# Attention scores as three products on half of the array's rows in place of four on all of them

**Trace summary.** The page is one execution under the profiler, slowest core; times in us unless marked ns, Lnnn a source line. Parts: engine busy times, 40 slices in busy tenths (PEclk is TensorE's granted clock), DMA queues, the critical chain, the costliest instruction groups (busy, mean ns, idle before and its releaser), DMA issues.

```text
span 1110.0 us, 18336 instructions
## 1 busy us (share of the span) xinstructions
PE 1082.8 (98%) x5912; PEld 959.8 (86%) x5912; DVE 723.2 (65%) x1781; ACT 776.6 (70%) x1370; POOL 676.3 (61%) x831
## 2 busy tenths in 40 slices
PE   6997999999999999999999999999999999999998
PEld 4876998999988888888888888888888888899998
DVE  5995877878486878673767776755566766333332
ACT  5886887988586878783868777765666766455543
POOL 3556776777666666665566666664655554466564
PEclk9998999999999999999999999999999999999999
DMA  4223444344534443345343343344343222344442
GB/s 132 67 65 101 140 144 127 117 146 135 161 113 128 122 120 111 109 119 149 95 132 110 111 122 111 115 139 114 109 119 100 83 76 76 106 141 123 125 131 87
DMA packets 76847, 128.61 MB, mean 116 GB/s; under 512 B 8656, under 2 KB 26064, under 8 KB 76752
## 3 DMA queue, kind: packets, MB, share of 16 engines
q1 hardware_dynamic: 76320, 127.04, 39.6%
q10 hardware_dynamic: 432, 0.39, 0.2%
HBM read 122.68 MB, written 4.72 MB: 115 GB/s over the span
## 4 chain that ended last, share of the span: by engine, by line
PE 88%; DVE 6%; ACT 3%; issue 2%; DMA 1%; POOL 0%; ACTq 0%; DVEq 0%; POOLq 0%
PE bank L810 23%; PE bank L812 23%; PE bank L811 23%; PE scores L780 7%; PE turned L792 5%; PE pv L804 3%; PE pv L805 3%; DVE top L614 2%; PE turned L790 1%; DVE prob L627 1%; ACT prob L493 1%; DVE p_lo L644 1%; PE pv L802 1%; DMA tau_in<-tau 1%; DVE p_hi L649 0%
## 5 line engine op out<-in xcount | busy, mean ns | idle before, releaser
L410 POOL TENSOR_TENSOR w_lo<-w_raw,w_hi 128x512 fp32r<-128x512 f32 x320 | 413.9, 1300 | 173.3 <-ACT w_hi L487 168.9
L487 ACT ACTIVATE w_hi<-w_raw 128x512 fp32r<-128x512 f32 x320 | 199.6, 624 | 63.6 <-PE bank L812 63.5
L810 PE MATMUL bank<-x_hi,w_hi 128*128 128x512 f32 (+1 forms) x640 | 241.1, 377 | 1.8 <-DVE g_lo L683 1.2
L810 PE MATMUL bank<-g_hi,w_hi 128*128 128x512 f32 (+1 forms) x640 | 238.1, 372 | 1.1 <-DVE g_lo L683 1.0
L812 PE MATMUL bank<-x_hi,w_lo 128*128 128x512 f32 (+1 forms) x640 | 236.9, 370 | 0.0
L811 PE MATMUL bank<-x_lo,w_hi 128*128 128x512 f32 (+1 forms) x640 | 236.8, 370 | 0.0
L812 PE MATMUL bank<-g_hi,w_lo 128*128 128x512 f32 (+1 forms) x640 | 235.8, 368 | 0.0
L811 PE MATMUL bank<-g_lo,w_hi 128*128 128x512 f32 (+1 forms) x640 | 235.6, 368 | 0.0
L493 ACT ACTIVATE prob<-scores,edge 128x576 f32<-128x576 f32 x132 | 98.1, 743 | 118.9 <-DVE edge L620 118.5
L614 DVE TENSOR_REDUCE top<-scores 128x1 f32<-128x576 f32 x132 | 99.9, 757 | 92.9 <-PE scores L780 92.2
L509 ACT ACTIVATE p_hi<-turned 128x640 fp32r<-128x640 f32 x144 | 101.4, 704 | 55.7 <-PE turned L792 55.1
(11 more groups left out here) (69 smaller groups left out, 1685.7 us busy)
## 6 DMA issues: line engine op xcount, KB each, us to landing
w_raw<-weights SPq DMA_DIRECT2D x320, 256.0 KB, 2.7
k_raw<-k_in SPq DMA_DIRECT2D x64, 288.0 KB, 2.8
v_raw<-v_in SPq DMA_DIRECT2D x64, 160.0 KB, 2.6
yT<-y_out SPq DMA_DIRECT2D x12, 256.0 KB, 3.2
q_raw<-q_in SPq DMA_DIRECT2D x14, 192.0 KB, 2.9
q_raw<-q_in SPq DMA_DIRECT2D x16, 160.0 KB, 2.9
q_raw<-q_in SPq DMA_DIRECT2D x16, 128.0 KB, 2.8
q_raw<-q_in SPq DMA_DIRECT2D x16, 96.0 KB, 2.7
```

The source lines that it names most:

```text
L410: nc.gpsimd.tensor_tensor(w_lo[:, slot], w_raw[:, slot], f32(w_hi[:, slot]), ALU.subtract).then_inc(w_lo_ready, 1)
L487: nc.scalar.activation(w_hi[:, slot], w_raw[:, slot], ACT.Copy).then_inc(w_hi_ready, 1)
L810: nc.tensor.matmul(out, w_hi[:, slot, i], moving_hi, start=first, stop=False)
```

**Old kernel.**

| | before |
|---|---|
| time, median of 3 | 1110.7 us (1110.43 to 1111.66) |
| the profiled execution: its time, its span | 1111.76 us, 1110.0 us |
| TensorE products: busy, share, count | 1082.8 us, 98%, 5912 |
| TensorE weight loads: busy, share | 959.8 us, 86% |
| VectorE, ScalarE, GpSimd busy | 723.2, 776.6, 676.3 us |
| granted TensorE clock, mean | 0.997 |

**Computes.**

```python
scores = (1.0 / np.sqrt(64)) * np.matmul(q, k.transpose(0, 1, 3, 2))     # (4, 8, 576, 576)
thresh = np.max(scores, axis=-1, keepdims=True) - tau
scores = np.where(scores >= thresh, scores, -1e9)
attn = np.exp(scores - np.max(scores, axis=-1, keepdims=True))
attn = attn / (np.sum(attn, axis=-1, keepdims=True) + 1e-09)
x = heads_side_by_side(np.matmul(attn, v))                               # (2304, 512)
h = x @ w_in                                                             # (2304, 2048)
x = (h * np.clip(h + 3.0, 0.0, 6.0) / 6.0) @ w_out
r = np.maximum(x @ w_in2, 0.0)
y = (r * r) @ w_out2
```

**Patch.**

`q_st` becomes two tiles, `q_hi` and `q_lo`, each with a head's 64 rows twice. The first 288 keys are multiplied on rows 0 to 63 and the last 288 on rows 64 to 127, each by three products (hi·hi, lo·hi, hi·lo) of 64 rows; the two halves alternate. The product of the two lower parts is left out. GpSimd's subtraction for the lower part of q covers 128 rows in place of 64. `SPAN`, the length of the rows that hold queries and probabilities, goes from 512 to 384; the longest stretch of queries is 384.

```diff
-SPAN = 512
+SPAN = 384
...
-        q_st = [sb(f"q_st{x}", [P, SPAN + REM], F32R) for x in range(2)]
+        q_hi = [sb(f"q_hi{x}", [P, SPAN + REM], F32R) for x in range(2)]
+        q_lo = [sb(f"q_lo{x}", [P, SPAN + REM], F32R) for x in range(2)]
...
-                rows = q_st[x][D:P, q_slots(h)]
                 pool.wait_ge(q_hi_ready, h + 1)
                 pool.wait_ge(k_lo_ready, h)
-                nc.gpsimd.tensor_tensor(rows, q_raw[x][D:P, 0:JOBS[h // 2].length], f32(rows),
-                                        ALU.subtract).then_inc(q_lo_ready, 1)
+                nc.gpsimd.tensor_tensor(q_lo[x][:, q_slots(h)], q_raw[x][:, 0:JOBS[h // 2].length],
+                                        f32(q_hi[x][:, q_slots(h)]), ALU.subtract).then_inc(q_lo_ready, 1)
...
-                for i, (x, k) in enumerate([(x, k) for k in (k_hi, k_lo) for x in heads]):
-                    if t == 0 and i == 1:
+                products = [(x, q, k) for q, k in ((q_hi, k_hi), (q_lo, k_hi), (q_hi, k_lo)) for x in heads]
+                for i, (x, q, k) in enumerate(products):
+                    if t == 0 and i == 2:
                         pe.wait_ge(first_lo, 2)
                     for half in range(2):
-                        last = nc.tensor.matmul(scores_of(t)[:, half], q_st[x][:, tile_columns(t, x)],
-                                                k[:, x, half * HALF:half * HALF + HALF],
-                                                start=(i == 0), stop=(i == 2 * len(heads) - 1))
+                        rows = slice(half * D, half * D + D)
+                        last = nc.tensor.matmul(scores_of(t)[:, half], q[x][rows, tile_columns(t, x)],
+                                                k[rows, x, half * HALF:half * HALF + HALF],
+                                                start=(i == 0), stop=(i == len(products) - 1))
                 last.then_inc(scores_ready, 1)
```

More of the change, by code:

```diff
@@ L469, in upper_qk @@
                 act.wait_ge(q_loaded[x], 16 * (h // 2) + 16)
-                nc.scalar.activation(q_st[x][:, q_slots(h)], q_raw[x][:, 0:job.length],
+                nc.scalar.activation(q_hi[x][:, q_slots(h)], q_raw[x][:, 0:job.length],
                                      ACT.Copy).then_inc(q_hi_ready, 1)
@@ L548, in _ @@
                     act.dma_start(tau_in[:], tau.partition_broadcast(P)).then_inc(tau_loaded, 16)
-            act.wait_ge(consts, 6)
+            act.wait_ge(consts, 8)
             nc.scalar.activation(act_t[:, 0, 0:1], half_col[:], ACT.Exp)
@@ L599, in _ @@
         def _(dve):
-            nc.vector.memset(q_st[0][:, SPAN:SPAN + REM].bitcast(F32), 0.0).then_inc(consts, 1)
-            nc.vector.memset(q_st[1][:, 0:REM].bitcast(F32), 0.0).then_inc(consts, 1)
+            for part in (q_hi, q_lo):
+                nc.vector.memset(part[0][:, SPAN:SPAN + REM].bitcast(F32), 0.0).then_inc(consts, 1)
+                nc.vector.memset(part[1][:, 0:REM].bitcast(F32), 0.0).then_inc(consts, 1)
             nc.vector.memset(half_col[:], 0.5).then_inc(consts, 1)
@@ L606, in _ @@
             nc.vector.tensor_scalar(lag[:], tau_in[:], 1.0 / SCALE, None, ALU.mult).then_inc(consts, 1)
-            dve.wait_ge(consts, 6)
+            dve.wait_ge(consts, 8)
             def row_maximum(t):
@@ L706, in first_head @@
             def first_head():
-                rows = q_st[0][D:P, q_slots(0)]
                 dve.wait_ge(q_hi_ready, 1)
-                nc.vector.tensor_tensor(rows, q_raw[0][D:P, 0:JOBS[0].length], f32(rows),
-                                        ALU.subtract).then_inc(first_lo, 1)
+                nc.vector.tensor_tensor(q_lo[0][:, q_slots(0)], q_raw[0][:, 0:JOBS[0].length],
+                                        f32(q_hi[0][:, q_slots(0)]), ALU.subtract).then_inc(first_lo, 1)
                 dve.wait_ge(k_hi_ready, 1)
@@ L849, in _ @@
             pe.wait_ge(ident_ready, 1)
-            pe.wait_ge(consts, 6)
+            pe.wait_ge(consts, 8)
             def keep_busy(count):
```

**After the run.** The kernel now needs 2.2% more time.

| | before | after |
|---|---|---|
| time, median | 1110.8 us (1110.43 to 1111.66) | 1135.1 us (1134.98 to 1135.59) |
| ratio | | 1.0218, 95% interval 1.0201 to 1.0236 |
| span of the profiled execution | 1110.0 us | 1133.3 us |
| TensorE products: busy, count | 1082.8 us, 5912 | 1112.3 us, 6232 |
| TensorE weight loads: busy | 959.8 us | 940.3 us |

The change makes the kernel 24.3 us slower. The other three engines do the same work within 1 us. TensorE has 320 products more and its weight loads are busy for less time, since two of them now lie under each other.

A forecast was written before the change was run, and what follows sets the result against it. TensorE was taken to bound the kernel, with the chain of waits on it for 88% of the span; pairing saves 18 us, ending at 1093 us, and a little lost at changes of form gives 1095 us, range 1088 to 1136.

The forecast's parts named there:

- TensorE bounds the kernel, so the score products move the end almost one for one.: Whole kernel after the lead: chain of waits on TensorE for 88% of the span, score products 7%, 78 us.
- The two products of a pair run at once, and a pair takes one turn of 0.133 us.: Score tiles after the lead: three turns, 0.40 us a tile in place of 0.53; called the open point.
- the 18 us of gain: Score products after the lead: 544 / 4 x 0.133 us taken away by pairing, ending at 1093 us.
- A little is lost where the stream goes over to half the rows and back.: TensorE stream around score tiles: a small loss expected, hence 1095 us in place of 1093.
- the likeliest case: Whole kernel: paired score products overlap, with a little lost at the changes of form; 1095 us, faster 0.55.
- If the array empties at each change of form, 0.16 us twice in 120 tiles, the kernel ends at 1131 us.: Rival, at both ends of each score tile: 38 us lost; no chance of its own, slower in all 0.38.
- If the halves do not overlap at all, or their loads follow one after another, the kernel is slower.: Rivals, score tiles: no overlap 36 us more, 1147 us; serial loads 1111 to 1128 us; no separate chances.
- The estimate for serial loads: Score tiles' weight loads: six take 0.66 us a tile, part of 18 us lost, 1111 to 1128 us; no separate chance.

**Why the prediction was wrong.**

The main cause: every score tile now changes the form of TensorE's products twice, from 128 rows to 64 and back, and each change costs 0.18 us. With one small 64-row product added ahead of each of 120 score tiles, the kernel before took 1166.59 us, and with the same product on 128 rows 1123.18 us: 43.4 us for 240 changes. The gain of the pairs was there, but it is smaller. The sum is 43.4 us for the changes less 18 us for the pairs, 25 us; the change measured 24.3 us, from 1110.8 to 1135.1.

- *TensorE bounds the kernel, so the score products move the end almost one for one.* Right for all that comes after the lead, the first 24 score tiles, which run before the feed-forward work. With everything of the change kept but the score products back on all 128 rows (four a tile, and the scale halved for the doubled rows; one low-order product left out), the kernel took 1110.7 us, as before. All 24 us come from the form of the score products, and the feed-forward work starts at 88.7 us before and 88.6 us after, so they come after the lead. Over the whole kernel TensorE's products are busy for 29.5 us more and the span is 23.3 us longer; the rest fell into time in which TensorE had been idle, most of it in the lead.
- *The two products of a pair run at once, and a pair takes one turn of 0.133 us.* Right. In the trace after the change the pairs are recorded at one time, their weight loads too (two in 0.19 us), and pairs in the middle of a tile are 0.13 us apart. With each tile's three pairs made twice, the kernel took 61.3 us more; without the 6.6 us by which the feed-forward work began later, that is 0.134 us for each further pair (three in each of 136 groups of what were four products). So the 18 us of gain (136 x 0.133) hold, and the sum above closes with them.
- *A little is lost where the stream goes over to half the rows and back.* This step failed: the likeliest case gave it 2 us in all (1093 to 1095), and it is 43. In the trace after the change each going over shows two delays. The stream waits: 0.32 us from the last full product to the first pair in place of 0.22 to 0.24, and 0.22 us from the last pair to the next full product in place of 0.13. Then the weight load that belongs to the new form is exposed, with no product to cover it: it starts with its own product and not one product earlier, and the first pair holds the stream for 0.24 us in place of 0.13, the first full product after the tile for 0.34 in place of 0.23. Together that is about 0.4 us a tile in the trace, and 0.36 us by the measured times of the two kernels with the small product, against 0.13 us gained.
- *If the array empties at each change of form, 0.16 us twice in 120 tiles, the kernel ends at 1131 us.* This was the rival that came nearest, 4 us below the measured time, but it was weighed too lightly. It counted only the tail of the product before the change, from a row's length and its distance to its successor. About half of what a change costs shows as the exposed load, and the wait itself as 0.08 to 0.1 us and not 0.16; the two errors nearly cancel, so the nearness of 1131 us is in part luck. Whether the array is empty in between stays open: the new form's load and product are recorded 0.07 us before the end of the product ahead, where within one form the next product is recorded 0.16 us before it, and recorded ends are modelled.
- *If the halves do not overlap at all, or their loads follow one after another, the kernel is slower.* Neither happened: the two loads of a pair are recorded together in 0.19 us, and a further pair took 0.134 us, one turn. The estimate for serial loads, a loss of up to 18 us, took 0.11 us a load from the transposes; by the 0.13 us that was read for loads of score products it would have been (6 x 0.13 - 0.53) x 136 = 34 us.

The Trainium skill, TensorEngine Tiling (Array Packing), Key Properties, states that a change of tiling mode drains TensorE and that different tiles load and multiply in parallel. The second the traces show; of the first they show the wait and the late load, 0.18 us a change by the runs, and not the emptying itself. The Trainium skill, TensorE: Matmul & The Clock Gate, section The mechanism, says in its list of what overlaps that a weight load overlaps a running matmul only where the row groups differ, and ahead of that list that a load into the background weight buffer is pulled ahead as well. The list alone does not fit the trace of the kernel with the small product on 128 rows: with all products on 128 rows a load began at 491.10 us beside the full product of 491.09 us and ahead of its own product at 491.33. What loses that lead here is the change between 128 and 64 rows.

**What to carry to other kernels.**

Here a pair of half-height products took the time of one product, but a stay in that form has to pay for entering and leaving it: 0.36 us, against 0.133 us saved per four products turned into three pairs. By these two numbers such tiles would pay only if about three tiles' score products (0.36 / 0.133) shared one stay; that is an estimate, since no run here put several tiles into one stay. Dropped singly into a stream of full-height products, they lost. When a stream of products goes from full height to half and back, count the changes first, and price each as a wait plus one exposed weight load.

**What the runs showed of the hardware that was not expected.**

- A change between 128-row and 64-row products delays the weight load until the stream has come over: the load was recorded at the start of its own product in the changed kernel (489.66 and 490.25 us) and in the kernel with one small 64-row product (506.02 and 506.32 us), never one product ahead. In all 120 tiles after the lead it begins at most 0.03 us before its product, at both changes and in both kernels.
- The price of a change hardly depends on how long the stay is: with one 64-row product a tile it was 0.36 us for two changes by the measured times, and the gaps around six pairs (0.32, 0.24, 0.24 and 0.33 us) are within 0.02 us of those around three (0.32, 0.24, 0.22 and 0.34).
- A change in the count of columns alone did not bring the delay. In the timeline of products of the kernel before, a transpose on 128 rows and 64 columns comes right after this full product:

```profile
503.03 0.39 PE L812 MATMUL bank<-g_hi,w_lo 128*128 128x512 f32 x1
```

The transpose (128*64, 503.26 us) starts 0.23 us after the full product, the usual pace, and the transposes on all columns begin 0.11 us later, at 503.37 us, the pace that they keep among themselves (four of them last 0.60 us and one 0.27: (0.60 - 0.27) / 3). On the way back a single start misleads. The next full product is recorded at 503.72 us and its successor at 504.04, 0.32 us later, but from 503.26 to 504.04 us it is 0.78 us, just five transposes of 0.11 and one full product of 0.23. So a delay is read from a whole stretch, as the 1.25 us around a score tile after the change against 1.00 before, and not from one start.
